# Position bias: eight result buffers, more PSUM banks during the fill, and one result in six on ScalarE

## The chip, the cores and the metric

The kernel runs on one core of a Trainium2 chip. The metric is the device time of one execution in microseconds; the time before is the median of three runs.

## The reference

Attention with a position bias, followed by two mixture layers. B = 4 batches, H = 8 heads, S = 576 positions, D = 64.

```python
scores = scale * np.matmul(q, k.transpose(0, 1, 3, 2))
psi_rel = np.log1p(np.abs(rel))                    # rel[i, j] = i - j
psi_i = np.log1p(np.maximum(pos[:, None], 1.0))
x = (psi_rel / psi_i)[..., None]
h = np.maximum(x @ w1 + b1, 0.0)                   # 32 hidden units
bias = h @ w2                                      # S x S x 8 heads
scores = scores + bias.transpose(2, 0, 1)[None]
...                                                # softmax over the last axis
attention = np.matmul(attn, v)
x = np.maximum(np.maximum(x @ w1, x @ w2), x @ w3) @ w_out
out = (1 / (1 + np.exp(-(x @ w_gate))) * (x @ w_val)) @ w_out2
```

The change concerns only how `bias` is made, and when.

## The kernel before

**The bias.** A row i of the bias depends on |i - j| alone, apart from the factor 1 / psi_i. So the class `PositionBias` computes, for 16 rows at a time (a tile; 36 tiles), values over the distance. Each tile passes through four steps:

1. Three maxima on VectorE (`maxima`, L212) and one relu on ScalarE (`relu`, L232) make the hidden units of the 16 rows. They write `pb_unit`, which has two sets; maxima and relu of tile t wait for the sum of tile t - 2.
2. `sum` on TensorE (L261): 4 or 8 groups of matmuls into PSUM. The trace calls its target `pb_acc` or, where the bank belongs to the scores, `at_score`.
3. `flush`, the result: two instructions that scale the sum and mirror it into a buffer of `bias_out`, on VectorE (L218, `take_vector`) or on ScalarE (L238, `take_scalar`). `on_vector(t)` says which. Result t writes buffer t modulo `OUTS`, so it waits until that buffer's last store has landed.
4. `store` on SP (L180): a DMA of 295.5 KB to `scratch_bias` in HBM.

Tiles are made in the order of `ORDER`: first the four tiles of the last 64 rows, then from row 0 up. Width falls from 576 columns to 304 around tile 21 and rises to 512 at tile 35. Attention reads the bias back from HBM, in 5 tiles of queries (`load_bias`, three DMAs each, L321 to L323). SP issues the first of them after the store of tile 4, and the next after tiles 12, 20 and 28; ahead of each it waits until all stores so far have landed. SP takes its work strictly in order.

**When the tiles are made.** Tiles 0 to 11 (`PRE` = 12) are made ahead of attention, with four pairs of PSUM banks in turn: sum t waits for result t - 4, and result t is issued three tiles later (`LAG`). The other 24 are made between the steps of attention, two in each loop iteration s from -3 to 8: tiles 12 and 13 at s = -3, 14 and 15 at s = -2, 16 and 17 at s = -1, 18 and 19 at s = 0, and so on to 34 and 35 at s = 8. They all go through one bank, `one`, the fourth bank of the scores' area; each sum waits for the result before it.

**The order of the work** is written out by hand for each engine. One iteration s is:

- TensorE: the scores of step s + 3 (L677; in half banks at L684 from step 12 on), the sum of tile 12 + 2(s + 3), for s >= 0 the turning of step s (L645), the next tile's sum, for s > 0 the product of step s - 1 (L708). The scores wait until the bias and minimum of the step before are done.
- VectorE: invert (L525), bias and minimum of step s + 3 for two heads (L517), three maxima, for s >= 0 `take_upper`, the odd tile's result where `on_vector` says so, three maxima.
- ScalarE: for s >= 2 `take_out`, for s >= -2 the exps of step s + 2 (L572), the even tile's result, a relu, the odd tile's result if it is ScalarE's, for s >= 0 `take_lower` (L579 or L582), a relu.

The first four steps of attention have one exp each and 64-row tiles; from step 4 on there are two. The turned tiles use the four banks behind the scores' area: `turn_lower`, `turn_upper`, `turn_r` and `out`, which are the banks of the pairs 2 and 3 of the bias. After s = 8 attention goes on to step 79, and the two mixture layers follow.

`Map` holds the places in SBUF. The result buffers begin at 26960 (`BIAS_OUT`).

Of the kernel before, what the change touches and what calls it, by code (L numbers as in the profile page):

```python
# [21 lines left out]
P = 128  # L22
# [3 lines left out]
def wait(eng, sem, value):  # L26

    if value > 0:
        eng.wait_ge(sem, value)


class Space:
# [5 lines left out]
    def ps(self, name, shape):  # L38
        return self.ctx.enter_context(self.nc.psum_tensor(self.prefix + name, shape, F32))
# [12 lines left out]
class PositionBias:  # L52
# [3 lines left out]

    PRE = 12
    ACCS = 4  # L60
    LAG = 3
    VEC = 3

    def __init__(self, nc, ctx, S, HEADS, HID, hidden, logs, bias_dram, early):
# [11 lines left out]
        self.BANK = 512  # L76
        self.OUTS = carried.OUTS
        self.rows_of = bias_dram.rearrange("h (s i) m -> s i h m", i=ROWS)
        free = carried.CHUNKS[0]

        def sb(name, shape):
            nonlocal free
            free += (shape[1] + 7) // 8 * 8
            return carried.place("pb_" + name, shape, free - (shape[1] + 7) // 8 * 8)
# [11 lines left out]
        self.unit = [[sb(f"unit{e}{v}", [P, S]) for v in range(4)] for e in range(2)]  # L96
        self.outb = [carried.outb[:, (S + ROWS) * i:(S + ROWS) * (i + 1)] for i in range(self.OUTS)]
        with ExitStack() as own:
            ps = Space(nc, own, "pb_").ps
            self.pairs = [ps(f"acc{i}", [P, 2, self.BANK]) for i in range(self.ACCS)]  # L100
        self.one = None
# [32 lines left out]

    def acc(self, t, piece):
        assert t < self.PRE or piece == 0
        return self.pairs[t % self.ACCS][:, piece] if t < self.PRE else self.one

    def on_vector(self, t):
        return t % 3 == 1 if t < self.PRE else t % 2 == 1 and t >= self.PRE + 4  # L140

    def wait_flushed(self, eng, t):

# [6 lines left out]
    def flush(self, engine_op, t):  # L150
# [4 lines left out]
        for n, step in ((back, -1), (ahead, 1)):  # L155

            d0 = 0 if n == w else 1
            at = 0 if step < 0 else back - 1 + d0
            dst = self.outb[t % self.OUTS][:, at:at + n - d0]
            if n == w and len(self.pieces(t)) == 2:  # L160
                pair = self.pairs[t % self.ACCS]
                dst = dst.rearrange("p (a c) -> p a c", a=2)
# [12 lines left out]
    def store(self, sp, t):  # L175


        ahead, back = self.reach(t)
        self.wait_flushed(sp, t)
        sp.dma_start(self.rows_of[self.ORDER[t]][:, :, self.S - back + 1:self.S + ahead],  # L180
                     self.outb[t % self.OUTS][:, 0:back + ahead - 1]).then_inc(self.stored[t % self.OUTS], 16)
        i, past = divmod(t + 1 - self.EDGE, P // self.ROWS)
        if past == 1:
            for n in range(self.OUTS):
                sp.wait_ge(self.stored[n], 16 * ((i * (P // self.ROWS) + self.EDGE) // self.OUTS))
            self.early.load_bias(sp, 0, i)

    def vector_start(self, dve):
        nc = self.nc
        nc.vector.memset(self.head_c[:], 0.0).then_inc(self.cleared, 1)  # L190
        dve.wait_ge(self.hid_loaded, 16)
        dve.wait_ge(self.log_loaded, 16)
        nc.vector.tensor_scalar(self.u[:], self.dist, self.hid[:, 1:2], None, ALU.mult).then_inc(self.u_done, 1)
        nc.vector.tensor_scalar(self.off[:], self.rowl, self.hid[:, 0:1], None, ALU.mult).then_inc(self.off_done, 1)
        nc.vector.tensor_scalar(self.noff[:], self.rowl, self.hid[:, 0:1], -1.0, ALU.mult, ALU.mult).then_inc(self.noff_done, 1)
        dve.wait_ge(self.u_done, 1)
        dve.wait_ge(self.noff_done, 1)

    def vector_constant(self, dve):
# [3 lines left out]
        own = slice(0, self.VEC * self.BLK)  # L203
        self.nc.vector.tensor_scalar(self.head_c[own, :], self.pairs[self.ACCS - 1][own, 1, 0:1], 8.0, None,
                                     ALU.mult).then_inc(self.const_ready, 1)
# [34 lines left out]
    def tensor_constant(self, pe):  # L240
        pe.wait_ge(self.hid_loaded, 16)
        for v in range(self.VEC):
            last = self.nc.tensor.matmul(self.pairs[self.ACCS - 1][self.BLK * v:self.BLK * v + self.BLK, 1, 0:2],
                                         self.heads, self.hid[:, 0:2], start=True, stop=True)
        last.then_inc(self.const_ps, 1)

    def sum(self, pe, t):
        if t > self.PRE:
            self.wait_flushed(pe, t - 1)
        elif t == self.PRE:  # L250
            self.wait_flushed(pe, self.PRE - self.ACCS + 1)
        elif t >= self.ACCS:
            self.wait_flushed(pe, t - self.ACCS)
        if t == self.ACCS - 1:
            pe.wait_ge(self.const_ready, 1)
        pe.wait_ge(self.max_done, self.VEC * (t + 1))
        pe.wait_ge(self.relu_done, (4 - self.VEC) * (t + 1))
        for piece, n in enumerate(self.pieces(t)):
            for v in range(4):

                last = self.nc.tensor.matmul(self.acc(t, piece)[self.BLK * v:self.BLK * v + self.BLK, 0:n], self.heads,  # L261
                                             self.unit[t % 2][v][:, n * piece:n * piece + n], start=True, stop=True)
        last.then_inc(self.summed, 1)


class AttentionInputs:
# [57 lines left out]

    def load_ident(self, sp):
        sp.dma_start(self.ident[:], self.ident_dram).then_inc(self.id_loaded, 16)

    def last_bias(self, sp, tiles):

        for stored in self.bias_stored:  # L330
            sp.wait_ge(stored, 16 * (tiles // len(self.bias_stored)))
        self.load_bias(sp, 0, self.TILES - 1)


def attention(nc, given, made, order, B, H, S, D, x_dram, ahead):
# [8 lines left out]
    FULL, REM, TILES = given.FULL, given.REM, given.TILES  # L344
# [32 lines left out]
    def tile(s):  # L377


        return made.PRE + 2 * (s + LEAD)  # L380
# [16 lines left out]
    stored = carried.x_stored  # L397
# [21 lines left out]
    def of_unit(u, last):  # L419


        own = [s for s in range(NS) if order[s][0] == u]
        return (own[-1] if last else own[0]) + 1

    def of_tile(pair, i):


        return [s for s in range(NS) if order[s][1] == i and order[s][0] // B == pair][-1] + 1
# [6 lines left out]
    def sync(sp):  # L435
        made.sync_start(sp)
        given.load_qk(sp, 0)
        given.load_ident(sp)
        given.load_qk(sp, 1)
        for t in range(made.PRE):  # L440
            made.store(sp, t)
            if t in (made.EDGE, made.EDGE + 3):
                given.load_qk(sp, 2 + (t - made.EDGE) // 3)
        for s in bias_steps:
            made.store(sp, tile(s))
            if s < 1:
                given.load_v(sp, s + LEAD)
            made.store(sp, tile(s) + 1)
            if s in (1, 2):
                (given.load_qk, given.load_v)[s - 1](sp, 4)  # L450
            for i in range(TILES):
                if of_tile(0, i) - LEAD == s - 1:
                    sp.wait_ge(biased, 2 * of_tile(0, i))
                    given.load_bias(sp, 1, i)
        given.last_bias(sp, made.TILES)
        for i in range(TILES):
            if of_tile(0, i) - LEAD > bias_steps.stop - 2:
                sp.wait_ge(biased, 2 * of_tile(0, i))
                given.load_bias(sp, 1, i)
        next_bias = range(2 * B - 1, UNITS - 1, B)  # L460
        for u in range(UNITS):
            if u in next_bias:
                for i in range(TILES):

                    sp.wait_ge(biased, 2 * of_tile(u // B, i))
                    given.load_bias(sp, u // B + 1, i)
            if u and u + given.LOADS - 1 < UNITS:

                sp.wait_ge(summed, of_unit(u - 1, True))
                given.load_qk(sp, u + given.LOADS - 1)  # L470
                given.load_v(sp, u + given.LOADS - 1)
            if u:
                store(sp, u - 1)
            ahead.sync(sp, u)
        store(sp, UNITS - 1)
# [159 lines left out]
    def tensor(pe):  # L635
# [84 lines left out]
        for s in range(-LEAD, NS):  # L720
            if s + LEAD < NS:
                scores(s + LEAD)
            if s in bias_steps:
                made.sum(pe, tile(s))
            if s == 0:
                for t in (made.PRE - 2, made.PRE - 1):
                    made.wait_flushed(pe, t)
            if s >= 0:
                turn_tile(s)
            if s in bias_steps:  # L730
                made.sum(pe, tile(s) + 1)
            if s > 0:
                product(s - 1)
# [31 lines left out]
class Map:  # L765
# [4 lines left out]

    OUTS = 4
    HALF = 288
    CHUNK = 2 * HALF
    ACTS = 2 * 7 * 2 * HALF
# [6 lines left out]
    XO = 24448  # L783
    IDENT = 26752
    SMALL = 26880
    BIAS_OUT = 26960
    CHUNKS = (29328, 2304, 10368, 18432)
    X_RAW = (27024, 0, 27024, 44560)
    SLOTS = ((37392, 39184), (40976, 42768), (44560, 46352))
# [15 lines left out]
    def __init__(self, nc, ctx, S, rows):  # L805
        self.nc = nc
        self.first = (nc.sbuf_base + 31) // 32 * 32
        self.space = Space(nc, ctx, "")
        self.outb = self.place("bias_out", [P, self.OUTS * (S + rows)], self.BIAS_OUT)
        self.x_stored = [self.space.sem(f"x_stored{e}") for e in range(4)]  # L810
# [1002 lines left out]
```

## Time and profile before

| | |
|---|---|
| median of three runs | 1013.72 us (1013.58 to 1018.66) |
| profiled execution: time | 1013.06 us |
| profiled execution: span | 1011.1 us |
| TensorE matmuls busy | 967.0 us, 96% of the span |
| VectorE, ScalarE, GpSimd busy | 706.1, 442.2, 227.0 us |
| the bias stage | from the start to about 92.8 us |

The time is what one execution takes; the span is the part of it from the first to the last recorded instruction. Busy times of different engines overlap. A high busy share says that an engine has little room left over the whole kernel, not that it is the limit in a given stretch; for that the waits and the timeline of the stretch are read.

### The profile page before, as it was taken

Reading aid. Unit: us, or ns where it says so; the run is one execution under the profiler, and the core shown is the slowest. Engines: PE = TensorE matmul, PEld = TensorE weight load, DVE = VectorE, ACT = ScalarE, POOL = GpSimd, SP = SyncE. Lnnn points to the kernel's source line nnn. Section 1 sums busy time; section 2 is a strip of 40 time slices with the busy share of each in tenths; the row PEclk is TensorE's granted clock in tenths of the full one; section 3 lists DMA queues with packets and bytes.
Section 4 is the critical chain, followed back from the end, with each engine's and each line's share of the span. In section 5 each row is a group of like instructions: output and inputs, shape, how many; then the busy total and the mean of one; then the engine's idle time right before and its main releaser. Section 6 shows DMA issues by size and latency. Waiting matters only on the chain.

```text
span 1011.1 us, 21874 instructions
## 1 busy us (share of the span) xinstructions
PE 967.0 (96%) x8662; PEld 868.3 (86%) x8662; DVE 706.1 (70%) x1632; ACT 442.2 (44%) x1035; POOL 227.0 (22%) x349
## 2 busy tenths in 40 slices
PE   5689999999988999999999999999999999999998
PEld 2246877877878999999999999999999999788886
DVE  7698778776769996987946758787877778512110
ACT  6687788878775111111126642314232233423110
POOL 0023566556468212110010041121111110000000
PEclk9799999999999999999999999999999999999999
DMA  5776364445031022031243212322313117634320
GB/s 154 255 216 180 107 249 143 145 144 158 26 119 60 1 92 66 22 115 64 83 139 106 72 42 82 97 78 59 124 37 113 48 49 253 215 98 152 105 93 31
DMA packets 80756, 110.94 MB, mean 110 GB/s; under 512 B 7696, under 2 KB 49296, under 8 KB 80656
## 3 DMA queue, kind: packets, MB, share of 16 engines
q1 hardware_dynamic: 80656, 109.56, 33.9%
q8 instruction: 69, 1.13, 0.5%
q14 instruction: 31, 0.25, 0.1%
HBM read 67.97 MB, written 41.56 MB: 108 GB/s over the span
## 4 chain that ended last, share of the span: by engine, by line
PE 85%; DVE 9%; issue 2%; POOL 1%; ACT 1%; DMA 1%; SPq 0%; DVEq 0%; POOLq 0%; ACTq 0%
PE bank L1637 44%; PE bank L1673 14%; PE at_score L684 8%; PE bank L1656 8%; PE at_out L708 6%; DVE at_prob L517 4%; PE at_turn_lower L645 2%; PE at_score L261 1%; DVE pb_unit L212 1%; ACT bias_out L238 1%; PE at_score L677 1%; PE pb_acc L261 1%; DVE bias_out L218 1%; DVE t_lo L890 1%; DMA scratch_bias<-bias_out 1%
## 5 line engine op out<-in xcount | busy, mean ns | idle before, releaser
L1637 PE MATMUL bank<-t_hi,u_hi 128*128 128x288 f32 x1176 | 346.4, 295 | 4.2 <-DVE u_v L1310 3.1
L1637 PE MATMUL bank<-t_hi,u_lo 128*128 128x288 f32 x1176 | 346.9, 295 | 0.0
L1637 PE MATMUL bank<-t_lo,u_hi 128*128 128x288 f32 x1176 | 346.6, 295 | 0.0
L1637 PEld LDWEIGHTS bank<-t_hi,u_hi 128*128 128x128 f32 x1176 | 220.9, 188 | 5.7 <-DVE u_v L1310 3.8
L1637 PEld LDWEIGHTS bank<-t_lo,u_hi 128*128 128x128 f32 x1176 | 221.0, 188 | 0.0
L1637 PEld LDWEIGHTS bank<-t_hi,u_lo 128*128 128x128 f32 x1176 | 221.0, 188 | 0.0
L1493 ACT COPY u_p<-bank 128x288 f32<-128x288 f32 x84 | 33.1, 394 | 262.9 <-PE bank L1637 262.9
L517 DVE CUSTOM_DVE_ANT_0 at_prob<-at_score,ai_bias 128x576 f32<-128x576 f32 x128 | 91.7, 754 | 41.2 <-PE at_score L684 41.2
L487 POOL TENSOR_SCALAR at_prob<-at_prob,at_rinv 128x576 f32<-128x576 f32 x128 | 93.9, 746 | 92.5 <-DVE at_rinv L525 92.5
L572 ACT ACTIVATE at_prob<-at_prob,at_low 128x576 f32<-128x576 f32 x128 | 98.3, 772 | 0.0
L708 PE MATMUL at_out<-at_pt,ai_qkv 128*64 128x128 f32 (+1 forms) x1600 | 97.1, 267 | 1.0 <-issue 0.6
L978 POOL TENSOR_TENSOR u_sums<-u_raw 128x256 f32<-128x256 f32 x21 | 16.4, 779 | 353.6 <-PE bank L1637 219.0
L684 PE MATMUL at_score<-ai_qkv 64*128 64x288 f32 x544 | 84.4, 428 | 7.4 <-DVE at_low L517 5.7
L1334 DVE TENSOR_TENSOR u_r<-u_tmp,u_r 128x288 f32<-128x288 f32 x192 | 91.4, 497 | 0.0
L708 PEld LDWEIGHTS at_out<-at_pt,ai_qkv 128*64 128x64 f32 x1600 | 79.2, 137 | 11.5 <-issue 5.9
L1673 PE MATMUL bank<-dn_h,g_h 128*128 128x512 f32 x216 | 85.3, 395 | 0.6 <-DVE g_l L1371 0.6
L1371 DVE TENSOR_TENSOR g_l<-g_raw,g_h 128x768 fp32r<-128x768 f32 x36 | 32.2, 953 | 75.7 <-ACT g_h L1525 75.7
L1673 PE MATMUL bank<-dn_l,g_h 128*128 128x512 f32 x216 | 84.9, 393 | 0.0
L1673 PE MATMUL bank<-dn_h,g_l 128*128 128x512 f32 x216 | 84.7, 392 | 0.0
L684 PEld LDWEIGHTS at_score<-ai_qkv 64*128 64x128 f32 x544 | 47.9, 186 | 25.7 <-DVE at_low L517 12.7
L1581 ACT ACTIVATE u_r<-u_r 128x288 f32<-128x288 f32 x96 | 40.1, 444 | 65.9 <-DVE u_r L1317 50.4
L1301 DVE TENSOR_TENSOR u_u<-u_p,bank 128x288 f32<-128x288 f32 x84 | 37.8, 450 | 31.8 <-PE bank L1637 30.4
(107 smaller groups left out, 1687.9 us busy)
## 6 DMA issues: line engine op xcount, KB each, us to landing
scratch_g<-u_r SPq DMA_DIRECT2D x24, 576.0 KB, 2.9
g_raw<-scratch_g SPq DMA_DIRECT2D x8, 1536.0 KB, 6.8
scratch_bias<-bias_out SPq DMA_DIRECT2D x36, 295.5 KB, 3.3
ai_qkv<-in_qkv SPq DMA_DIRECT2D x16, 608.0 KB, 5.6
scratch_h<-u_r SPq DMA_DIRECT2D x12, 576.0 KB, 2.9
h_raw<-scratch_h SPq DMA_DIRECT2D x8, 864.0 KB, 4.8
ai_qkv<-in_qkv SPq DMA_DIRECT2D x16, 320.0 KB, 4.9
ai_bias<-scratch_bias SPq DMA_DIRECT2D x16, 288.0 KB, 2.9
```

What stands on the lines that cost most here:

```text
L487: nc.gpsimd.tensor_scalar(pr, pr, rinv[:, column(s, a):column(s, a) + 1], 1.0, ALU.mult, ALU.mult).then_inc(normed, 1)
L517: nc.vector.tensor_tensor_reduce(out=view(probs(s, a)[own]), in0=(score if s < FOUR else halves)[a][own], in1=view(bias[own, n]), scale=-( ...
L572: nc.scalar.activation(probs(s, a), probs(s, a), ACT.Exp, scale=-1.0, bias=low[:, c:c + 1], accum_out=total[:, c:c + 1]).then_inc(exped, 1)
L684: last = nc.tensor.matmul(halves[a][:, half], queries[a], k[e][rows[a], HALF * half:HALF * half + HALF], start=True, stop=True)
L708: last = nc.tensor.matmul(outp[D * a:D * a + D, 0:own.stop - own.start], v[e][:, 2 * FULL + a if n == FULL else FULL * a + n], blocks(turn ...
L1301: op(u.u2[:], u.p1[n % 2][:], b, ALU.add).then_inc(u.u2_done, 1)
L1334: done = op(to[k], new[k], to[k], alu)
L1493: copy(u.p1[n % 2][:], bank[4 * (n % 2)][:, 0:HALF]).then_inc(u.p1_done, 1)
L1581: nc.scalar.activation(up2.part(c, k), up2.part(c, k), ACT.Sigmoid).then_inc(up2.gated, 1)
L1637: last = nc.tensor.matmul(to, w[:, weight, kt], t[c][:, act, kt], start=(kt == 0 and s == 0), stop=(kt == 1 and s == 2))
L1656: last = nc.tensor.matmul(bank[t % 8][:, 0:HALF], w[f][:, d * P:d * P + P], h[q % 2][:, f], start=(f == 0 and s == 0), stop=(f == KF - 1 a ...
L1673: last = nc.tensor.matmul(bank[t % 8][:], g[k % 3][:, f, at:at + P], w[f][:], start=(f == 0 and s == 0), stop=(f == KF2 - 1 and s == 2))
```

## The change

There are eight result buffers in place of four (`OUTS`), at another place (`BIAS_OUT`); the waits ahead of the bias loads count the stores of each of the eight. Tiles 12 to 17 no longer use the bank `one` but, in turn, the first bank of pair 2 and of pair 3; their sums wait for the result two tiles before, and the turning of step 0 waits for results 16 and 17. Of the odd tiles from 17 on, those with t modulo 6 equal to 5 (17, 23, 29 and 35) have their result on ScalarE instead of VectorE.

```diff
+    ONE = 18
...
     def acc(self, t, piece):
         assert t < self.PRE or piece == 0
-        return self.pairs[t % self.ACCS][:, piece] if t < self.PRE else self.one
+        if t < self.PRE:
+            return self.pairs[t % self.ACCS][:, piece]
+        return self.pairs[2 + t % 2][:, 0] if t < self.ONE else self.one
 
     def on_vector(self, t):
-        return t % 3 == 1 if t < self.PRE else t % 2 == 1 and t >= self.PRE + 4
+        return t % 3 == 1 if t < self.PRE else t % 6 in (1, 3) and t >= self.PRE + 4
...
         if past == 1:
-            for n in range(self.OUTS):
-                sp.wait_ge(self.stored[n], 16 * ((i * (P // self.ROWS) + self.EDGE) // self.OUTS))
+            self.wait_stored(sp, i * (P // self.ROWS) + self.EDGE)
             self.early.load_bias(sp, 0, i)
+
+    def wait_stored(self, sp, tiles):
+
+        for n in range(self.OUTS):
+            wait(sp, self.stored[n], 16 * len(range(n, tiles, self.OUTS)))
...
     def sum(self, pe, t):
-        if t > self.PRE:
+        if t > self.ONE:
             self.wait_flushed(pe, t - 1)
-        elif t == self.PRE:
+        elif t == self.ONE:
             self.wait_flushed(pe, self.PRE - self.ACCS + 1)
+        elif t >= self.PRE:
+            self.wait_flushed(pe, t - 2)
...
-        given.last_bias(sp, made.TILES)
+        made.wait_stored(sp, made.TILES)
+        given.load_bias(sp, 0, TILES - 1)
...
             if s == 0:
-                for t in (made.PRE - 2, made.PRE - 1):
+                for t in (made.ONE - 2, made.ONE - 1):
                     made.wait_flushed(pe, t)
...
-    OUTS = 4
+    OUTS = 8
...
-    BIAS_OUT = 26960
+    BIAS_OUT = 37392
```

## Rows read from the trace of the kernel before

**Rows 1.** The page: busy time of each engine; chain that ended last, by engine

```profile
PE 967.0 (96%) x8662; PEld 868.3 (86%) x8662; DVE 706.1 (70%) x1632; ACT 442.2 (44%) x1035; POOL 227.0 (22%) x349
...
PE 85%; DVE 9%; issue 2%; POOL 1%; ACT 1%; DMA 1%; SPq 0%; DVEq 0%; POOLq 0%; ACTq 0%
```

**Rows 2.** Busy time by stretch: PE, PEld, DVE, ACT, POOL, clock, DMA share, GB/s

```profile
12.00:20.00 8.00, 5.84 (x84) 2.48 (x80) 7.72 (x19) 6.76 (x14) 0.00 (x0) 1.00 0.53 153
...
26.30:28.50 2.20, 0.00 (x0) 0.00 (x0) 0.00 (x0) 0.00 (x0) 0.00 (x0) 1.00 1.10 374
...
29.90:34.00 4.10, 4.10 (x16) 1.75 (x16) 2.75 (x7) 1.56 (x3) 0.00 (x0) 0.50 0.93 312
...
98.80:130.00 31.20, 31.07 (x476) 26.01 (x476) 21.85 (x63) 25.29 (x71) 17.52 (x32) 1.00 0.50 149
```

**Rows 3.** Timeline, 24 to 30 us: start, duration, engine, line [idle before, releaser]

```profile
24.00 2.29 DVE L212 TENSOR_SCALAR pb_unit<-pb_u,pb_noff 128x464 f32<-128x464 f32 x6
24.55 0.66 ACT L232 ACTIVATE pb_unit<-pb_u,pb_off 128x448 f32<-128x448 f32 x1
...
25.30 0.98 PE L261 MATMUL pb_acc<-pb_unit,pb_hid 128*32 128x464 f32 x8 [1.09 <-ACT pb_unit L232]
...
28.56 1.08 ACT L238 ACTIVATE bias_out<-pb_acc,pb_head_c,pb_log 128x95 f32<-128x95 f32 x2 [3.35 <-DMA scratch_bias<-bias_out]
...
29.89 2.47 PE L677 MATMUL at_score<-ai_qkv 64*128 64x64 f32 x8 [3.61 <-ACT bias_out L238]
```

**Rows 4.** The buffers' stores: time from issue to landing

```profile
DMA to landing us min/median/max: 3.0/3.3/6.1
```

**Rows 5.** Timeline, 30 to 53 us, the fill and s = 0

```profile
30.10 1.15 DVE L212 TENSOR_SCALAR pb_unit<-pb_u,pb_noff 128x432 f32<-128x432 f32 x3
...
32.29 1.72 PE L261 MATMUL at_score<-pb_unit,pb_hid 128*32 128x448 f32 x8
...
33.35 0.76 DVE L517 CUSTOM_DVE_ANT_0 at_prob_rem<-at_score,ai_bias 64x576 f32<-64x576 f32 x1
...
35.22 1.67 PE L261 MATMUL at_score<-pb_unit,pb_hid 128*32 128x432 f32 x8 [1.21 <-ACT bias_out L238]
...
38.45 0.77 ACT L572 ACTIVATE at_prob_rem<-at_prob_rem,at_low 128x576 f32<-128x576 f32 x1
39.12 0.19 ACT L572 ACTIVATION_READ_ACCUMULATOR at_prob_rem<-at_prob_rem,at_low 128x1 f32 x1
...
42.08 1.34 PE L677 MATMUL at_score<-ai_qkv 64*128 64x64 f32 x8
...
49.62 0.77 PE L261 MATMUL at_score<-pb_unit,pb_hid 128*32 128x336 f32 x8 [0.75 <-ACT bias_out L238]
...
51.44 1.07 DVE L218 TENSOR_SCALAR bias_out<-at_score,pb_log,pb_head_c 128x255 f32<-128x255 f32 x2
...
52.56 0.75 PE L261 MATMUL at_score<-pb_unit,pb_hid 128*32 128x320 f32 x8 [0.90 <-DVE bias_out L218]
```

**Rows 6.** Timeline, s = 2 (tile 23) and s = 5 (tile 29)

```profile
59.10 0.75 PE L261 MATMUL at_score<-pb_unit,pb_hid 128*32 128x320 f32 x8 [0.75 <-ACT bias_out L238]
...
59.41 0.42 ACT L579 COPY at_pt<-at_turn_lower 128x320 f32<-128x320 f32 x1
...
62.62 1.08 ACT L238 ACTIVATE bias_out<-at_score,pb_head_c,pb_log 128x336 f32<-128x336 f32 x2 [0.27 <-PE at_score L261]
...
71.58 0.88 PE L261 MATMUL at_score<-pb_unit,pb_hid 128*32 128x400 f32 x8 [0.19 <-DVE bias_out L218]
...
73.67 0.91 PE L261 MATMUL at_score<-pb_unit,pb_hid 128*32 128x416 f32 x8 [0.50 <-ACT bias_out L238]
74.06 0.58 ACT L582 COPY at_pt<-at_turn_lower 128x512 f32<-128x512 f32 x1
...
75.86 0.27 ACT L592 COPY at_xo<-at_out 128x128 f32<-128x128 f32 x1 [0.50 <-PE at_out L708]
...
78.02 1.09 ACT L238 ACTIVATE bias_out<-at_score,pb_head_c,pb_log 128x432 f32<-128x432 f32 x2 [0.37 <-PE at_score L261]
```

More of the change, by code:

```diff
@@ L326, in load_ident @@
         sp.dma_start(self.ident[:], self.ident_dram).then_inc(self.id_loaded, 16)
[L328 to L332, printed above, removed]
 def attention(nc, given, made, order, B, H, S, D, x_dram, ahead):
```

## The prediction, made before the change was run

> **What bounds the kernel now.** I read the page first. TensorE is busy for 96% of the span and is 85% of the chain that ended last [rows 1], so over most of the kernel a microsecond taken off another engine is worth nothing. The change touches only the stage that makes the position bias, so I looked at that stage with the busy times by stretch. After it (98.8 to 130 us) TensorE is busy 31.07 of 31.20 us. Inside it there are holes: 0.00 of 2.20 us on all four compute engines from 26.3 to 28.5 us, while the DMA engines show a share of 1.10 and move 374 GB/s [rows 2]. What the stage loses at its front shifts everything behind it, since what follows is TensorE work in a fixed order. So the question is how much earlier the last bias tile is summed.
>
> The timeline then names the waits. Tile 9's result on ScalarE begins at 28.56 us, after 3.35 us of idling for a store of `bias_out`; result 10 on VectorE and the first scores on TensorE (29.89 us, 3.61 us of waiting for ScalarE) hang on it [rows 3]. It is the buffer that is missing: result 9 writes buffer 1 of four, whose last user, tile 5, was stored behind three bias loads and one input load in SP's queue. A store takes 3.0 to 6.1 us to land [rows 4].
>
> After the hole TensorE's granted clock is 0.50 of full, the lower level, 1.2 GHz [rows 2]. It had just stood still. Scores take 2.47 us there and 1.34 us at 42.08, where the clock is up again; a sum takes 1.72 and 1.67 us against 0.77 to 0.91 later [rows 3, 5, 6].
>
> In the fill steps (s = -3 to -1) tiles 12 to 17 all go through the one bank, so each sum waits for the result before it: 32.29, then 35.22 after 1.21 us of waiting for ScalarE's result [rows 5]. From s = 0 on there is the same ping-pong, and it is tight: sum, result on ScalarE, sum, product, scores, sum.
>
> **The change, part by part.** All times of the new schedule come from the old timeline's durations: a result 1.08, three maxima 1.15, a relu 0.66, an exp 0.77 with its 0.19 read, bias and minimum 0.76 for each of two heads with about 0.1 for the reads, scores 1.34 [rows 3, 5].
>
> *Eight buffers.* ScalarE ends the relu of tile 12 at 24.55 + 0.66 = 25.2 and can begin result 9 at once; sum 11 ends at 26.28, result 9 at 26.3. The scores can begin at 26.4 in place of 29.89: 3.4 to 3.5 us. Result 10 starts when the maxima end, 24.00 + 2.29 = 26.29. With eight buffers result t waits for the store of t - 8; result 13, the next that could meet a late store (tile 5's, which held result 9 until 28.5), comes after 28.5 in the new schedule too. The bytes are the same, only closer together; a landing of even 6.1 us is short against eight tiles at some 2.2 us. The new place of the buffers is read and written by the same instructions; I cost it at nothing, since the weight slots that share it are filled units later, long after the last store.
>
> *The clock.* With the hole gone, TensorE goes from sum 11 (ends 26.28) to the scores at 26.4. From 12 to 20 us it is busy 5.84 of 8.00 us in bursts and is granted 1.00 [rows 2]. I take the full clock. The schedule below leaves it nowhere idle for the 3.61 us of [rows 3]. The Trainium skill (TensorE: Matmul & The Clock Gate, A second HAM failure mode: psum-queue depth-cycling) warns that cycling through PSUM banks with short idle gaps between groups can make the clock swing; the trace's 1.00 over the bursts on four rotating pairs speaks against it here.
>
> *Two more banks in the fill.* Now engine by engine. VectorE: result 10 to 27.4, maxima 13 to 28.5, bias and minimum to 30.1, then a step is 1.6 + 2.3 = 3.9 us. TensorE: scores to 27.75, sum 12 to 28.65, and a step is 1.34 + two sums of 0.9 = 3.1 us; it now no longer waits for the result of the tile before. ScalarE: two results and two relus are 2 x 1.08 + 2 x 0.66 = 3.5 us, with an exp of 0.96 from s = -2 on 4.4 us. So ScalarE sets the pace. Starting result 12 at 28.65: s = -3 ends at 32.1, s = -2 at 36.5, s = -1 (result 17 is now here, one of the moved ones) at 40.9; then exp 0.96 and result 18, to 43.0. Turning tile 0 waits for result 17, which is ready 3 us before that. Sum 19 starts at 43.05 against 49.62 [rows 5]: 6.6 us earlier, of which 3.4 are the buffers'.
>
> *One more at s = 0.* In the old kernel VectorE is behind there: result 19 begins at 51.44, and sum 20 at 52.56 is 2.94 us after sum 19. In the new one VectorE ends its s = 0 work at about 43.0, so result 19 follows sum 19 directly: 43.05 + 0.77 + 1.07 + 0.1 = 45.0 for sum 20. That is 7.6 us earlier.
>
> *Results 23, 29 and 35 moved to ScalarE.* A result costs 1.08 us on either engine [rows 5], so what counts is who has room. ScalarE idles 0.27 us before result 24 (62.62) [rows 6]. With result 23 it must wait for sum 23, which ends at 59.10 + 0.75 = 59.85, then work 1.08 us to 60.9, where it began `take_lower` at 59.41: 1.5 us later. Less the 0.27 and the short gaps before, result 24 is about 1.1 us late, and sum 25 waits for it, and everything behind: a loss of 1.1 us. Result 29: sum 29 ends at 73.67 + 0.91 = 74.6, so `take_lower` moves from 74.06 to 75.7, 1.6 us; the gap of 0.50 before 75.86 and of 0.37 before 78.02 give back 0.87; a loss of 0.8 us. Result 35 (s = 8) is the last and has no relu behind it; after it ScalarE is busy 25.29 of 31.20 us [rows 2], so its lateness fades: nothing. VectorE gets its 1.07 us back each time, but the ping-pong above doesn't wait for VectorE: only sum 26 does (0.19 us, 71.58), worth 0.2 us. Bounds: at least nothing, if ScalarE's lateness is taken up somewhere, at most 1.5 and 1.6 us.
>
> *The sum.* 7.6 - 1.1 - 0.8 + 0.2 = 5.9 us. The profiled execution took 1013.06 us with a span of 1011.1; the median shown is 1013.72. That makes 1007.2 from the one and 1007.8 from the other: I predict 1007.5. Half a per cent, about what a measurement can tell from no change, is 5.1 us, so the forecast lies only 0.8 us beyond it.
>
> **Rivals.** (a) *The moved results cost nothing.* For it: VectorE is full in these steps, and relief might start the maxima and biases earlier. Against: 0.27 and 0.37 us of idling before ScalarE's results, both ended by TensorE, are all the room it has there [rows 6]. It gives 7.6 + 0.2 = 7.8 us, 1005.6.
> (b) *The clock falls all the same in the fill.* For it: TensorE works only 3.1 of 4.4 us, in bursts. Against: 1.00 from 12 to 20 us [rows 2]. The rule of the Trainium skill named above (TensorE: Matmul & The Clock Gate, A second HAM failure mode: psum-queue depth-cycling) would lead here. A step at half clock is then TensorE's, 2.47 + 2 x 1.70 = 5.9 against 4.4 us; 3 steps are 4.5 us. 5.9 - 4.5 leaves 1.4 us, 1012.1. Two steps: 1010.6.
> (c) *The DMA engines are the limit, not the buffers.* For it: 374 GB/s at a share of 1.10. Then the stores queue and the bias loads behind them come late; the 3.4 us of the buffers are paid back, leaving 2.5 us, 1011. Against: even with that peak the slowest store landed 6.1 us after its issue, the median one after 3.3 [rows 4].
> (d) *Slower: the half clock outlasts the fill.* From s = 0 a step at half clock costs 1.13 for the scores, 1.7 for two sums and some 0.7 for the product, 3.5 us. With (b)'s 1.4 us left, it turns slower after 0.4 of such a step, and by more than 0.5% after 1.9. Against: in the old kernel the clock was up again by 42.08, although each sum still waited for a result [rows 5].
>
> **How the numbers follow.** The forecast (own range 1005.5 to 1009.3) 0.62; (a) 0.12; (b) 0.12; (c) 0.11; (d) 0.03. Faster by over half a per cent (below 1008.6) are (a), 0.45 of the forecast's 0.62, and 0.03 for mild kinds of (b) and (c): 0.60. (d)'s longer half is slower, with the unforeseen, 0.03. The rest, 0.37, is within 0.5%. The range takes in (a) below and (c) above, 1004.8 to 1011.2.
>
> **What would show it.** In the new profile: no wait of ScalarE or VectorE for stores of `bias_out`; scores at 26.4 us; a granted clock of 1.00 from 26 to 40 us; sum 20 near 45.0; result 24 waiting for nothing on ScalarE (it is late itself), and sum 25 behind it by 1.1 us more than in the neighbouring steps; first split scores (L684, 92.83 before) near 87. I am wrong if the clock row shows 0.50 after 26 us, if results 23 and 29 leave no mark in ScalarE's gaps, or if a new wait stands before the bias loads of tile 1.

## The result and the profile after

The changed kernel takes 1004.42 us (median of 6 runs, 1003.56 to 1005.10) against 1013.65 us (6 runs) for the kernel before: ratio 0.9905, 95% interval 0.9882 to 0.9929. A later job gave 1005.12 against 1012.54 us (17 runs), ratio 0.9915 (0.9899 to 0.9932). The two profiled executions took 1005.1 and 1013.06 us, 8.0 us apart. The forecast was 1007.5 with a range of 1004.8 to 1011.2: the way was right, but the median of 1004.42 lies 3.1 us below the forecast and below the range. The forecast's sum was a gain of 5.9 us, where the profiles show 8.0; most of the 3.1 us is there. Of the rest, 0.3 us came in when 1007.2 and 1007.8 were drawn together, and the changed kernel's profiled execution is 0.7 us above its median.

The medians are further apart than the profiles in part because the kernel before scatters, and it scatters with its clock. Of its executions in the later jobs, those with a mean granted clock of 0.997 took 1011.1 to 1013.9 us, those with 0.995 took 1012.3 to 1014.3, those with 0.993 took 1014.3 to 1015.2, and the two with 0.988 and 0.985 took 1017.9 and 1019.0. The changed kernel had 1.000 in every one of its runs.

The busy time by stretch comes first, of the changed kernel (columns as in [rows 2]).

```profile
20.00:26.30 6.30, 4.05 (x32) 0.75 (x32) 6.24 (x17) 5.59 (x11) 0.00 (x0) 1.00 0.60 152
26.30:28.50 2.20, 2.04 (x20) 1.07 (x17) 2.20 (x7) 1.63 (x3) 0.00 (x0) 1.00 0.98 362
28.50:34.00 5.50, 4.17 (x39) 1.65 (x37) 5.34 (x15) 5.21 (x11) 0.19 (x1) 1.00 0.99 349
34.00:38.00 4.00, 3.12 (x28) 1.50 (x28) 3.90 (x13) 4.00 (x10) 0.93 (x2) 1.00 0.44 162
```

The hole of [rows 2] at 26.3 us is gone: TensorE works 2.04 of those 2.20 us in place of 0.00. The clock is 1.00 in all stretches, where it was 0.50 from 29.9 to 34 us [rows 2]. The DMA engines are still nearly full (0.98 and 362 GB/s, where they were at 1.10 and 374), and now no compute engine waits for them. In the fill both VectorE (3.90 of 4.00 us) and ScalarE (4.00) have no room left.

The timeline at the old hole:

```profile
25.18 2.31 ACT L246 ACTIVATE bias_out<-pb_acc,pb_head_c,pb_log 128x95 f32<-128x95 f32 x4
25.37 0.99 PE L271 MATMUL pb_acc<-pb_unit,pb_hid 128*32 128x464 f32 x8 [1.09 <-ACT pb_unit L240]
...
26.51 1.32 PE L682 MATMUL at_score<-ai_qkv 64*128 64x64 f32 x8 [0.16 <-issue]
...
27.76 1.68 PE L271 MATMUL pb_acc<-pb_unit,pb_hid 128*32 128x448 f32 x16
```

Results 9 and 11 follow each other with no wait. The first scores start at 26.51 (29.89 in [rows 3]), and sums 12 and 13 run back to back, where a result lay between them in [rows 5]. Lines moved down by ten or less: the sum is L271 here, the scores L682, the result on ScalarE L246, the split scores L689.

For the rest I use three marks, as everything behind them is TensorE work in a fixed order: the start of sum 11 (tile 11), of sum 20, and of the first split scores.

| | sum 11 | sum 20 | split scores | 11 to 20 | 20 to split |
|---|---|---|---|---|---|
| before | 25.30 | 52.56 | 92.83 | 27.26 | 40.27 |
| changed | 25.37 | 43.58 | 84.76 | 18.21 | 41.18 |
| changed, second profile | 25.95 | 44.15 | 85.35 | 18.20 | 41.20 |

So 9.05 us are gained before sum 20 and 0.91 us lost after it. The two profiles of the changed kernel agree to 0.02 us in both stretches, which makes these a much finer measure than the total time, as long as nothing waits for a store. Where the hole is still there, the store ends it, whenever sum 11 came, and the start of the first scores is the better origin. The start of sum 11 itself moves by up to 1.4 us from profile to profile (24.60 to 25.95 us over all profiles here).

### The profile page after: what moved, and what is told of

It reads as the page before. It is cut to its first block, busy times and chain, and to the rows that moved or that the text cites. A ratio compares the mean times of both kernels' runs of the same rounds, so it can differ in the third digit from the quotient of the medians.

```text
span 1003.3 us, 21878 instructions
## 1 busy us (share of the span) xinstructions
PE 962.8 (96%) x8662; PEld 866.8 (86%) x8662; DVE 702.0 (70%) x1624; ACT 445.2 (44%) x1043; POOL 227.6 (23%) x349
## 4 chain that ended last, share of the span: by engine, by line
PE 86%; DVE 9%; issue 2%; ACT 1%; POOL 1%; DMA 0%; DVEq 0%; SPq 0%; POOLq 0%
PE bank L1642 45%; PE bank L1678 15%; PE at_score L689 8%; PE bank L1661 8%; PE at_out L713 6%; DVE at_prob L522 4%; DVE pb_unit L220 2%; PE at_turn_lower L650 2%; PE at_score L271 1%; ACT bias_out L246 1%; PE pb_acc L271 1%; DVE at_prob_rem L522 1%; DVE t_lo L895 1%; PE at_score L682 1%; PE at_turn_upper L650 0%
## 5 line engine op out<-in xcount | busy, mean ns | idle before, releaser
L689 PE MATMUL at_score<-ai_qkv 64*128 64x288 f32 x544 | 84.4, 428 | 7.5 <-DVE at_low L522 6.0
L689 PEld LDWEIGHTS at_score<-ai_qkv 64*128 64x128 f32 x544 | 47.9, 186 | 25.8 <-DVE at_low L522 12.8
```

The costliest lines, as they stand in the source:

```text
L689: last = nc.tensor.matmul(halves[a][:, half], queries[a], k[e][rows[a], HALF * half:HALF * half + HALF], start=True, stop=True)
```

## The experiments

Each difference is shown against the changed kernel, if nothing else is said; the `...` inside a line stands for its unchanged beginning. Most kernels were run once, and are read by their marks. These are the marks of all profiles; the clock is the mean of the profiled execution:

| kernel | 11 to 20 | 20 to split | clock |
|---|---|---|---|
| buffers_only | 20.24 | 40.29 | 1.000 |
| banks_only | 24.51 | 41.00 | 0.995 |
| no_move | 19.19 | 40.26 | 1.000 |
| engines_only | 31.75 | 41.19 | 0.988 |
| engines_again | 25.82 | 41.20 | 0.997 |
| warm_hole | 26.18 | 40.28 | 1.000 |
| outs_6 | 21.13 | 41.27 | 0.998 |
| more_relu | 20.60 | 41.18 | 1.000 |
| more_max | 20.16 | 41.19 | 1.000 |
| only_17 | 18.22 | 40.29 | 1.000 |
| only_17_again | 18.22 | 40.27 | 0.999 |

**The buffers alone.**

```diff
-    ONE = 18
+    ONE = 12
...
-        return ... else t % 6 in (1, 3) and t >= self.PRE + 4
+        return ... else t % 2 == 1 and t >= self.PRE + 4
```

> The eight buffers at their new place alone; one bank in the fill and the old choice of engine. Marks: the start of the first split scores (92.83 us before, 84.76 after) and of the first scores (29.89 before, 26.51 after). Theory A (the hole cost 3.4 us itself and, through the half clock behind it, about as much again): first scores at 26.5, granted clock 1.00 from 26 to 40 us, each fill step about 4.2 us though its sums still wait for results, first split scores at 85.7. Theory B (the clock is held up only by the denser fill that the two banks give): the clock is 0.50 in the fill here too, split scores at 89.4.

It took 1006.18 us in its one run, beside 1011.37 for the kernel before. The clock is 1.00 throughout, the scores start 1.15 us after sum 11 as in the changed kernel, and sum 11 to sum 20 falls by 7.02 us. The split scores came at 86.42, later than A's 85.7, but 0.5 us of that is a late start (sum 11 at 25.89). Theory A holds; B falls, since the single bank alone does not bring the clock down. Seven of the 9.05 us come from the buffers. The stretch behind sum 20 is as long as before (40.29 and 40.27 us), so the new place of the buffers costs nothing there.

**The banks alone.**

```diff
-    OUTS = 8
+    OUTS = 4
...
-    BIAS_OUT = 37392
+    BIAS_OUT = 26960
...
-        return ... else t % 6 in (1, 3) and t >= self.PRE + 4
+        return ... else t % 2 == 1 and t >= self.PRE + 4
```

> The two more banks in the fill alone, with four buffers and the old choice of engine. Theory A: the hole of 3.4 us stays, the first scores start at 29.9 and the clock falls to 0.50 behind it; the banks save the waits for the result before, but TensorE at half clock needs 5.9 us a step, so the split scores start at 91, 2 us early. Theory B: the denser fill brings the clock back sooner, split scores at 89.

The wait for the store stays (3.3 us on ScalarE), the split scores start at 91.18 us and the run took 1010.47. Theory A by its number. The clock did come back sooner than in the profile of the kernel before, as B says (0.67 from 34 to 38 us, where that one has 0.50), but engines_again below has 0.91 there without the banks, so this one profile doesn't show that the banks did it. The busy times of this kernel show the half clock behind the hole, and a second stretch of it within 50 to 60 us (0.83):

```profile
30.00:34.00 4.00, 3.73 (x16) 1.99 (x20) 2.64 (x7) 1.64 (x4) 0.00 (x0) 0.50 0.93 329
34.00:38.00 4.00, 4.00 (x28) 1.78 (x24) 3.04 (x9) 3.54 (x7) 0.00 (x0) 0.67 0.40 99
38.00:42.00 4.00, 3.51 (x36) 1.37 (x28) 3.91 (x12) 3.90 (x9) 0.69 (x2) 1.00 1.01 333
42.00:50.00 8.00, 5.13 (x50) 2.51 (x42) 7.81 (x23) 6.05 (x15) 1.37 (x4) 1.00 0.95 299
50.00:60.00 10.00, 8.61 (x106) 4.61 (x107) 9.66 (x30) 7.35 (x17) 1.88 (x4) 0.83 0.75 229
```

**No result moved.**

```diff
-        return ... else t % 6 in (1, 3) and t >= self.PRE + 4
+        return ... else t % 2 == 1 and t >= self.PRE + 4
```

> The changed kernel with all odd results from 17 on back on VectorE. Theory A: the moved results 23 and 29 cost 0.7 and 0.5 us, result 17 gains up to 0.5 us in the fill: split scores between 83.6 and 84.1 against 84.76. Theory B (the move pays): split scores after 84.8, since VectorE is full in the fill and at s = 4.

The split scores came at 85.08: later than A's 83.6 to 84.1, and by the number on B's side. The marks say why, and B's reason holds for one of the moves only. This profile began 0.26 us late (sum 11 at 25.63). Sum 11 to sum 20 is 0.98 us longer than in the changed kernel, and the stretch after it is 0.92 us shorter. That fits with result 17 on ScalarE gaining 0.98 us, twice what I allowed, and results 23 and 29 losing 0.92 us, so that the three cancel; only_17 below tests it. Against the buffers alone the banks are worth 20.24 - 19.19 = 1.05 us.

**The results moved, alone, twice.**

```diff
-    ONE = 18
+    ONE = 12
...
-    OUTS = 8
+    OUTS = 4
...
-    BIAS_OUT = 37392
+    BIAS_OUT = 26960
```

> Results 17, 23, 29 and 35 on ScalarE alone, with four buffers and one bank. Theory A (ScalarE is what sum 25 and sum 31 wait for): result 24 starts 0.7 us and result 30 0.5 us later against the steps around them, split scores at 94.0. Theory B (relief of VectorE pays for it, as it was full there): split scores at 92.8 or earlier.

The one run took 1017.49 us, the split scores came at 97.86. Both theories missed it. The stretch after sum 20 shows A's loss (41.19 against 40.27), but the fill shows something else. The busy times of this kernel:

```profile
26.00:28.50 2.50, 0.00 (x0) 0.00 (x0) 0.00 (x0) 0.00 (x0) 0.00 (x0) 0.90 0.99 367
28.50:30.00 1.50, 0.07 (x2) 0.10 (x2) 0.23 (x1) 1.09 (x2) 0.00 (x0) 0.50 0.88 302
30.00:34.00 4.00, 4.00 (x16) 1.68 (x16) 3.28 (x8) 1.63 (x3) 0.00 (x0) 0.50 0.93 340
34.00:38.00 4.00, 2.76 (x17) 1.22 (x15) 2.26 (x8) 2.60 (x5) 0.00 (x0) 0.50 0.58 159
38.00:42.00 4.00, 2.93 (x14) 0.77 (x10) 2.49 (x8) 2.38 (x7) 0.19 (x1) 0.50 0.89 288
42.00:50.00 8.00, 6.66 (x32) 2.19 (x32) 3.92 (x12) 4.47 (x10) 0.94 (x2) 0.50 0.44 124
50.00:60.00 10.00, 8.16 (x92) 4.41 (x88) 8.45 (x26) 7.87 (x17) 1.88 (x4) 0.90 0.68 190
```

The clock falls in the hole and stays at its lower level for more than 22 us, although TensorE works 6.66 of 8.00 us from 42 us on. Was that the moved result or chance?

> The four results on ScalarE alone, several times over, since its one profile had a granted clock of 0.50 from 28 to 51 us. Theory A (the length of the half clock behind the hole is a matter of chance, and the kernel before has it too in its runs of 1018 us): most runs are at 1012 to 1014 us with a mean clock of 0.995 to 0.997, a few at 1017 to 1019 with 0.985 to 0.988. Theory B (the moved result 17 thins out the fill and holds the clock down each time): nearly all runs at 1017 us and 0.988.

This is the same kernel. Twelve runs gave a median of 1012.06 us against 1012.54, ratio 0.9994 (0.9981 to 1.0007), with clocks of 0.993 to 0.998; the profile has the clock back before 38 us. Theory B falls. Of A, the part on most of the runs holds; the few at 1017 to 1019 us did not come among these twelve (highest 1014.82), though the kernel before had one such run in each of the three larger groups. How long the half clock lasts behind the same hole differs from run to run: sum 11 to sum 20 was 31.75 us in one profile and 25.82 in the next, although TensorE had stood still for longer in the second (4.38 against 4.02 us).

**TensorE kept busy in the hole.** The kernel before, with work for TensorE that nobody reads:

```diff
+        for n in range(12):
+            nc.tensor.matmul(made.pairs[1][32 * (n % 4):32 * (n % 4) + 32, 1, 0:512], made.heads, made.u[:, 0:512],
+                             start=True, stop=True)
         for t in (made.PRE - 4, made.PRE - 3):
             made.wait_flushed(pe, t)
```

> The kernel before with 12 matmuls more on TensorE between sum 11 and the first scores, into an unused bank, so that it works while the others wait for the store; nothing else is changed. Theory A (the idle hole drops the clock, and that costs as much as the hole): the scores still start near 29.9 us after the wait for the store, but the granted clock stays 1.00, sum 11 to sum 20 falls from 27.26 to 23.7 us, the time by 3.6 us. Theory B (the sparse ping-pong of the fill drops the clock by itself): clock 0.50 in the fill, no gain.

The median was 1011.25 us (10 runs) against 1012.48, ratio 0.9987 (0.9971 to 1.0004): 1.2 us by the medians, at most 2.9 by the interval, where A wanted 3.6. One reason is that the clock held in some runs only. Four of the ten had a mean clock of 1.000 and took 1010.4 to 1010.7 us; the other six had 0.997 or 0.998 and took 1011.1 to 1012.7. The other reason is in the profile, which is of a run with 1.000:

```profile
25.37 2.78 PE L724 MATMUL pb_acc<-pb_u,pb_hid 128*32 128x512 f32 x24
...
28.69 1.09 ACT L246 ACTIVATE bias_out<-pb_acc,pb_head_c,pb_log 128x95 f32<-128x95 f32 x2 [4.17 <-DMA scratch_bias<-bias_out]
...
29.88 1.32 PE L682 MATMUL at_score<-ai_qkv 64*128 64x64 f32 x8 [1.72 <-ACT bias_out L246]
...
33.95 1.09 ACT L246 ACTIVATE bias_out<-at_score,pb_head_c,pb_log 128x143 f32<-128x143 f32 x2 [2.37 <-DMA scratch_bias<-bias_out]
35.09 0.93 PE L271 MATMUL at_score<-pb_unit,pb_hid 128*32 128x432 f32 x8 [3.01 <-ACT bias_out L246]
```

The first half of A holds in this profile: with TensorE busy through most of the wait, the clock stays at 1.00 and scores take 1.32 us where they took 2.47 [rows 3]. The second half falls: the faster fill runs into the next late store, 2.37 us at result 12, which the slow clock had hidden. Sum 11 to sum 20 would put the clock's worth at 1.1 us (27.26 to 26.18), but sum 11 came 0.7 us earlier here while the store ended the hole at the same time (scores at 29.88 and 29.89). From the first scores to sum 20 it is 20.90 us against 22.67, and the split scores start at 91.06 against 92.83: at four buffers the clock is worth 1.8 us. With eight buffers the same stretch takes 19.09 us, 1.8 us less again, and all of that lies between sums 12 and 13 (2.16 us against 3.97 here), where the store was waited for. So the buffers' 7.02 us are 3.4 for the hole, 1.8 for the clock behind it and 1.8 for the next late store.

**Six buffers.**

```diff
-    OUTS = 8
+    OUTS = 6
```

> The changed kernel with six result buffers in place of eight. Result 11 then writes the buffer of tile 5, whose store landed at 28.5 us in the kernel before. Theory A (a result waits for one late store, and the store is late only because SP issues it behind the bias and input loads): result 11 waits about 2.1 us, to 28.4 us, sum 13 with it by 1 us, no later result waits, and sum 11 to sum 20 is 19.2 us against 18.21. Theory B (the DMA engines are behind as a whole): results 12 to 15 wait for stores too, 20.5 us or more.

It took 1007.18 us in its one run. Result 11 waits 2.62 us and sum 13 starts at 31.19 after TensorE idled 1.93 us. But two later waits, which A excluded, follow: 0.27 us at result 14 and 1.10 us at result 19:

```profile
42.39 1.10 ACT L246 ACTIVATE bias_out<-at_score,pb_head_c,pb_log 128x239 f32<-128x239 f32 x2
...
43.55 1.12 PE L271 MATMUL at_score<-pb_unit,pb_hid 128*32 128x336 f32 x8 [1.62 <-ACT bias_out L246]
...
44.60 2.50 PE L682 MATMUL at_score<-ai_qkv 64*128 64x64 f32 x8
45.19 1.08 DVE L226 TENSOR_SCALAR bias_out<-at_score,pb_log,pb_head_c 128x255 f32<-128x255 f32 x2 [1.10 <-DMA scratch_bias<-bias_out]
```

SP's own timeline there (L184 is the store, L331 the first bias load):

```profile
27.91 5.35 SPq L184 DMA_DIRECT2D scratch_bias<-bias_out  x5
37.39 0.34 SPq L331 DMA_DIRECT2D ai_bias<-scratch_bias  x1
...
40.59 1.18 SPq L184 DMA_DIRECT2D scratch_bias<-bias_out  x2
```

From sum 11 to sum 20 it is 21.13 us, 2.9 more than with eight buffers. By that number it is B's (20.5 or more), by the cause it is A's, and neither theory is whole. Result 19 writes the buffer of tile 13, whose store SP issued only at 40.59 us. SP stood at the bias loads behind tile 12 until all stores before had landed, as it does behind tile 4. So the lateness is SP's order, as A says, but it comes a second time. The scores take 2.50 us here, which is the lower clock once more.

**One relu more, one maximum more.** Into a spare buffer, for tiles 14 to 19 of the changed kernel:

```diff
     def relu(self, act, t):
         n = self.width(t)
         wait(act, self.summed, t - 1)
+        if self.PRE + 2 <= t <= self.PRE + 7:
+            self.nc.scalar.activation(self.spare[t % 2][:, 0:n], self.u[:, 0:n], ACT.Relu,
+                                      bias=self.column(self.off, t, 3))
```

> The changed kernel with one relu more on ScalarE for each of tiles 14 to 19, into a spare buffer that nobody reads. Sum 11 to sum 20 is 18.21 us without. Theory A (ScalarE sets the fill's pace, by the start-to-start spacing of 0.50 us of a relu): +3.0 us, 21.2. Theory B (by its duration of 0.63 us, as in the prediction): +3.8 us, 22.0. Theory C (VectorE sets the pace): under 1.5 us.

```diff
     def maxima(self, dve, t):
         n = self.width(t)
         wait(dve, self.summed, t - 1)
+        if self.PRE + 2 <= t <= self.PRE + 7:
+            self.nc.vector.tensor_scalar(self.spare[t % 2][:, 0:n], self.u[:, 0:n], self.column(self.noff, t, 0), None,
+                                         ALU.max)
```

> The changed kernel with one maximum more on VectorE for each of tiles 14 to 19, into a spare buffer that nobody reads; three maxima take 1.0 us, so six take 2.0 us. Theory A (ScalarE alone sets the fill's pace): under 0.7 us more from sum 11 to sum 20. Theory C (VectorE sets it, or both do): 2.0 us more.

With six relus more, sum 20 came 2.39 us later, under A's 3.0 and above C's 1.5; it had waited 0.51 us for VectorE anyway. Sum 19, which waits for ScalarE's result 18, starts 18.62 us after sum 11 in place of 15.65: 2.97 us later, 0.495 us for each. This mark was chosen after the run. There it is A's spacing of 0.50 us and not the 0.62 us of the duration. The added relu and its neighbours in the timeline of that kernel:

```profile
29.97 0.63 ACT L241 ACTIVATE pb_spare<-pb_u,pb_off 128x416 f32<-128x416 f32 x1
...
30.51 0.63 ACT L244 ACTIVATE pb_unit<-pb_u,pb_off 128x416 f32<-128x416 f32 x1
31.04 1.08 ACT L250 ACTIVATE bias_out<-pb_acc,pb_head_c,pb_log 128x159 f32<-128x159 f32 x2
```

The two later ones start 0.54 and 0.53 us after the one before, while each relu is itself shown as 0.63 us long.

With six maxima more, sum 20 comes 1.95 us later, the full 2.0 us of theory C; sum 19 comes 1.15 us later. So neither engine alone sets the pace. Work added to either delays sum 20. ScalarE had no room up to result 18; VectorE had some 0.8 us to spare ahead of sum 19 and none ahead of sum 20.

**Only result 17 moved.** The version to which these numbers point:

```diff
-        return ... else t % 6 in (1, 3) and t >= self.PRE + 4
+        return ... else t % 2 == 1 and t > self.PRE + 6
```

> The changed kernel with results 23, 29 and 35 back on VectorE and only 17 left on ScalarE. From sum 11 to sum 20 it was 27.26 us before, 19.19 with no result moved and 18.21 with all four; from sum 20 to the first split scores 40.27, 40.26 and 41.18. Theory A (17 pays 1.0 us in the fill, 23 and 29 cost 0.9 us after it, independently): 18.2 and 40.3 us, 0.9 us faster than the changed kernel, about 1003.5 us. Theory B (the later moves are what keeps VectorE in time after the fill): 41 us for the second stretch, no gain.

> The changed kernel once more, as the measure for the next one on the same chip. All theories: 8.0 us faster than the kernel before, by its profile, and a granted clock of 0.999 to 1.0 in every run, where the kernel before has 0.985 to 0.997.

> The changed kernel with only result 17 moved. Theory A (results 23 and 29 on ScalarE cost 0.9 us after the fill): the median is 0.9 us below the changed kernel's in the same job. Theory B (no cost): the two agree within 0.3 us.

Theory A, in both marks: 18.22 and 40.27 to 40.29 us. The first job gave 1003.84 us (4 runs), ratio 0.9917 (0.9902 to 0.9931) to the kernel before. In the second, beside the changed kernel on the same chip, it took 1003.93 us (1003.68 to 1004.39) against 1005.12 us (1004.01 to 1005.35), 1.2 us less. By its medians it is faster than both kernels, the fastest of those run here. The changed kernel itself (after_again) was 7.4 us below the kernel before by the medians of that job, where 8.0 was expected.

## Why the prediction fell short, step by step

**The buffers and the hole: right.** Predicted 3.4 to 3.5 us for the first scores, measured 3.38 (29.89 to 26.51). No later result of the changed kernel waits for a store, as predicted, and no compute engine waits for a bias load, so rival (c) did not happen either.

**The clock: right.** 1.00 from 26.3 us on; rivals (b) and (d) did not happen. But a half clock as long as (d) feared does happen, in engines_only, when the hole is there. The Trainium skill (TensorE: Matmul & The Clock Gate, A second HAM failure mode: psum-queue depth-cycling) would have the clock swing in the denser bank rotation; the trace disagrees, with 1.00 in the fill of the changed kernel.

**The fill: the step that failed.** "So ScalarE sets the pace", with 4.4 us for a step. I added up the durations of two results, two relus and an exp with its read. A step took 3.66 us on ScalarE, and at that size ScalarE is no longer the slower engine. The timeline of the changed kernel, one step from result 15 to result 17:

```profile
34.01 1.09 ACT L246 ACTIVATE bias_out<-pb_acc,pb_head_c,pb_log 128x191 f32<-128x191 f32 x2
...
34.97 0.62 ACT L240 ACTIVATE pb_unit<-pb_u,pb_off 128x368 f32<-128x368 f32 x1
...
35.47 0.79 ACT L577 ACTIVATE at_prob_rem<-at_prob_rem,at_low 128x576 f32<-128x576 f32 x1
...
36.22 1.10 ACT L246 ACTIVATE bias_out<-pb_acc,pb_head_c,pb_log 128x207 f32<-128x207 f32 x2
...
37.19 0.61 ACT L240 ACTIVATE pb_unit<-pb_u,pb_off 128x352 f32<-128x352 f32 x1
...
37.67 1.11 ACT L246 ACTIVATE bias_out<-pb_acc,pb_head_c,pb_log 128x223 f32<-128x223 f32 x2
```

Read the starts, not the lengths. A result of 1.09 us is followed after 0.96, a relu of 0.62 after 0.50, an exp of 0.79 after 0.75, with its read of about 0.2 behind it and overlapped: 0.96 + 0.50 + 0.75 + 0.97 + 0.48 = 3.66 us, where the durations give 4.4. The next instruction starts before the last one has ended. The Trainium skill (ScalarE: Activation LUTs, Rules for kernel authors) budgets about 0.3 us plus 0.83 ns an element for one; for the 368 columns of the relu shown that is 0.61 us, an estimate by that page. It agrees with the duration, 0.62 us, and is still too much for what one more costs in a full engine, 0.495 us by more_relu.

VectorE's step was predicted at 3.9 us and took 3.73 (32.08 to 35.81), the longer of the two. The chain of work that ended last, in order of time, of the changed kernel goes through VectorE here:

```profile
32.08 0.75 DVE at_prob_rem L522
...
32.87 0.76 DVE at_prob_rem L522
...
33.67 1.54 DVE pb_unit L220 x5
...
35.81 0.75 DVE at_prob_rem L522
```

The two steps are within 0.1 us of each other. What no_move and only_17 add is that with result 17 on VectorE the fill is 0.98 us longer: VectorE was then the slower one, and not ScalarE.

So sum 19 came 8.60 us earlier than before and not 6.6. The 2.0 us missed are 0.5, 0.7 and 0.8 us in the three steps and 0.2 us in the exp and result 18 behind them, less 0.1 us as result 12 began at 28.79 and not at 28.65. That is 2.0 of the 2.2 us that the forecast fell short by the marks; the two errors below point opposite ways, 0.6 us too much and 0.8 us too little.

**s = 0: right in kind, too large.** Result 19 was to follow sum 19 directly, worth 1.0 us; sum 20 still waited 0.51 us for VectorE, and it was worth 8.98 - 8.60 = 0.38 us.

```profile
43.58 0.74 PE L271 MATMUL at_score<-pb_unit,pb_hid 128*32 128x320 f32 x8 [0.51 <-DVE bias_out L226]
```

**The moved results: the sign right, the sizes off.** These are the rows of the changed kernel at s = 2, to be held against [rows 6]:

```profile
50.93 1.08 ACT L246 ACTIVATE bias_out<-at_score,pb_head_c,pb_log 128x320 f32<-128x320 f32 x2 [0.41 <-PE at_score L271]
...
51.91 0.42 ACT L584 COPY at_pt<-at_turn_lower 128x320 f32<-128x320 f32 x1
...
52.80 0.77 PE L271 MATMUL at_score<-pb_unit,pb_hid 128*32 128x336 f32 x8
...
54.33 1.09 ACT L246 ACTIVATE bias_out<-at_score,pb_head_c,pb_log 128x336 f32<-128x336 f32 x2
...
55.47 0.80 PE L271 MATMUL at_score<-pb_unit,pb_hid 128*32 128x352 f32 x8 [1.44 <-ACT bias_out L246]
```

`take_lower` began 2.24 us after sum 22 before and 3.72 us after it here, 1.5 us later, as predicted. But result 24 then was only 0.69 us late against its sum (1.53 us after it, 0.84 before), not 1.1. The idle time of 0.27 us was not all the room there was; the starts of the instructions between had been further apart than they had to be. At s = 5 it was 0.47 us (sum 30 to sum 31 took 2.61 us, 2.14 before) and not 0.8. With 0.25 us recovered, the loss was 0.91 us and not 1.7. The recovery is the 0.19 us in front of 71.58, which is sum 28, where the prediction wrote sum 26. The error is akin to that in the fill: durations and visible idle times don't show how close the starts can come. The bounds I gave included both. What I did not see at all is that the gain of result 17 (0.98 us) and the loss of 23 and 29 (0.92 us) cancel: my schedule had ScalarE as the bound of the fill, and there a result moved onto it could gain nothing.

**The sum.** Hole 3.38, rest of the fill 5.22 (I had 3.2), s = 0 0.38 (1.0), moved results with the recovery -0.91 (-1.7): 8.07 us, which is the shift of the split scores (92.83 to 84.76). The spans differ by 7.8. Rival (a)'s time, 1005.6, was nearest of all, by luck: (a) says that the moved results cost nothing, and they do cost. Why the second job's 1.2 us between only_17_again and the changed kernel is a little more than the marks' 0.9 is left open; it is within the scatter of the runs.

## What to carry to other kernels

When an engine is near its limit, cost its work by the distance between the starts of neighbouring instructions in a stretch without waits, not by their durations: here 3.66 us a step against 4.4. When two engines have steps within a tenth or two of each other, neither bound should be argued from alone; look which side has the dependency and move work only towards the one with room in that very stretch, as the same move gained 1.0 us in the fill and lost 0.9 us after it. An idle hole in front of TensorE can cost more than its own length, here 3.4 us and another 1.8 for the clock, and in this kernel taking it away also took most of the scatter out of the times. Measure a wait that a DMA ends from its end, not from the work before it.

## What the runs showed of the hardware

The lower clock behind the same hole lasted from under 8 us (engines_again, back before 38 us) to more than 22 us (engines_only), in two profiles of one kernel. It lasted although TensorE worked 16.4 of 22 us from 28 to 50 us. The kernel before shows the same spread in its times, 1011 to 1019 us with mean clocks of 0.997 down to 0.985. What decides when the clock returns is not settled by these runs.

Also not expected: speeding up TensorE behind the hole saved 1.16 us from the first scores to sum 12 and 1.80 from sum 13 to sum 14, but gained only 1.8 us in all, because a buffer's store was late at the next turn. The slow stretch had hidden the wait behind it.
